# Joining neighbouring products of the second perceptron's first layer, wide matmuls ahead of narrow ones

### What does this kernel compute?

```python
def _moe_ref(x, w_in, w_out):            # first perceptron
    h = x @ w_in
    r = np.maximum(h, 0.0)
    return (r * r) @ w_out

def _moe2_ref(x, w_in, w_out):           # second perceptron
    h = x @ w_in
    g = np.where(h >= 1, h, np.where(h <= -1, 0.0, (h + 1) ** 2 / 4))
    return g @ w_out
```

### What does the change do?

From the second pair on, the first and second, third and fourth, and sixth and seventh product are done together: the wide matmuls of both, then the narrow matmuls of both. The waits of the second product of a couple stand ahead of its wide matmuls, thus ahead of the narrow ones of the first. Blocks of the output product keep their places between the couples. The first pair keeps the old order.

```diff
+TOGETHER = ((0, 1), (2, 3), (4,), (5, 6))
...
-            def product(t, i, par, p):
+            def begin_product(t, i, p):
 
                 n = pair_number(t, i)
-                of_w, of_x, bank, begins = PRODUCTS[p]
+                of_x = PRODUCTS[p][1]
...
-                for w in (HI, LO):
-                    for j in range(2):
...
-                last.then_inc(product_ready, 1)
+
+            def product_of(t, i, par, p, w):
+
+                of_w, of_x, bank, begins = PRODUCTS[p]
+                for j in range(2):
+                    if of_x[0] == "sum":
+                        moving = x_sum_split(of_x[1])[:, :, j, :]
+                    else:
+                        k, n_half = of_x[1:]
+                        moving = x_t[:, par, :, 2 * k + j, n_half * HALF:(n_half + 1) * HALF]
+                    if of_w[0] == "sum":
+                        weights = w_sums_in(i % 2)[:, j, w, of_w[1] * P:(of_w[1] + 1) * P]
+                    else:
+                        f = i + of_w[1] * SLICE_PAIRS
+                        weights = w_in[:, 2 * of_w[2] + j, w, f * P:(f + 1) * P]
+                    if w == HI:
+                        nc.tensor.matmul(banks[:, bank, :].rearrange("p (x n) -> p x n", x=2), weights, moving,
+                                         start=(begins and j == 0), stop=False, skip_group_check=True)
+                    else:
+                        last = nc.tensor.matmul(banks[:, bank, HALF:], weights, moving[:, HI, :], start=False,
+                                                stop=(j == 1), skip_group_check=True)
+                if w == LO:
+                    last.then_inc(product_ready, 1)
...
-                    for p in range(NP):
-                        product(t, i, par, p)
-                        for _ in range((EARLIER_BLOCKS if n > 0 else EARLIER_BLOCKS_AT_FIRST).get(p + 1, 0)):
+                    for together in TOGETHER if n > 0 else ((p,) for p in range(NP)):
+                        for p in together:
+                            begin_product(t, i, p)
+                            product_of(t, i, par, p, HI)
+                        for p in together:
+                            product_of(t, i, par, p, LO)
+                        for _ in range((EARLIER_BLOCKS if n > 0 else EARLIER_BLOCKS_AT_FIRST).get(together[-1] + 1, 0)):
                             down_block(*earlier(n), next(blocks))
```

### Where does the old version spend its time?

How to read it: one execution, slowest core, us unless ns; L and a number is a source line. 1 busy time by engine, 2 the same in 40 slices (tenths; PEclk the granted TensorE clock), 3 DMA queues, 4 the chain that set the end, 5 groups by cost and what they waited for, 6 DMA issues and landing times.

```text
span 1597.7 us, 26226 instructions
## 1 busy us (share of the span) xinstructions
PE 1585.9 (99%) x9582; PEld 1323.9 (83%) x9582; DVE 1090.6 (68%) x2044; ACT 762.4 (48%) x1722; POOL 249.3 (16%) x322
## 2 busy tenths in 40 slices
PE   8999999999999999999999999999999999999999
PEld 6888888888888888888887888888888888888887
DVE  5778776666767776663146777777777777777765
ACT  5564444444344444433455454545454545555543
POOL 5644031120404010000342000000000000000000
PEclk9999999999999999999999999999999999999999
DMA  9534132221313221200335353434353433444341
GB/s 195 142 87 119 34 113 53 71 83 44 119 24 106 54 80 34 67 15 16 130 96 181 106 159 102 144 98 158 106 158 106 133 119 120 131 132 132 106 132 54
DMA packets 174508, 162.11 MB, mean 101 GB/s; under 512 B 117280, under 2 KB 123424, under 8 KB 172080
## 3 DMA queue, kind: packets, MB, share of 16 engines
q0 software_dynamic: 44448, 96.54, 20.4%
q1 hardware_dynamic: 127280, 63.26, 14.3%
q10 hardware_dynamic: 2656, 0.66, 0.2%
HBM read 133.17 MB, written 27.26 MB: 100 GB/s over the span
## 4 chain that ended last, share of the span: by engine, by line
PE 98%; DVE 1%; DMA 0%; issue 0%; ACT 0%; POOL 0%; DVEq 0%; POOLq 0%
PE banks L709 25%; PE banks L705 25%; PE banks L635 24%; PE banks L689 14%; PE banks L692 7%; PE banks L805 1%; PE banks L817 1%; DMA w_in_split<-w_in_sums_split 0%; PE banks L763 0%; PE banks L646 0%; PE banks L793 0%; DVE prob_sum L1310 0%; DVE score_max L1284 0%; POOL w_out_split L505 0%; DVE prob_sum_inverse L1336 0%
## 5 line engine op out<-in xcount | busy, mean ns | idle before, releaser
L709 PE MATMUL banks<-w_out_split,hidden_split 128*128 128x512 f32 x1728 | 441.6, 391 | 1.1 <-DVE stage L1261 1.1
L705 PE MATMUL banks<-hidden_split,w_out_split 128*128 128x512 f32 x1728 | 418.4, 391 | 0.0
L635 PE MATMUL banks<-x_t_split,w_in_split 128*128 128x512 f32 x1716 | 409.2, 389 | 0.0
L705 PEld LDWEIGHTS banks<-hidden_split,w_out_split 128*128 128x128 f32 x1728 | 322.5, 188 | 67.5 <-issue 0.3
L635 PEld LDWEIGHTS banks<-x_t_split,w_in_split 128*128 128x128 f32 x1716 | 322.0, 188 | 66.7
L709 PEld LDWEIGHTS banks<-w_out_split,hidden_split 128*128 128x128 f32 x1728 | 303.8, 188 | 49.8 <-DVE stage L1261 1.5
L1060 ACT ACTIVATE banks<-banks 128x512 f32<-128x512 f32 x144 | 84.6, 587 | 378.1 <-PE banks L635 376.4
L1382 DVE TENSOR_TENSOR hidden_split<-banks,hidden_split 128x512 fp32r<-128x512 f32 x144 | 99.6, 692 | 210.8 <-ACT banks L1065 209.7
L1133 ACT COPY hidden_in_parts<-banks 128x512 f32<-128x512 f32 x288 | 169.0, 587 | 138.8 <-PE banks L692 137.3
L689 PE MATMUL banks<-x_t_split,w_in_split 128*128 128x512 f32 x720 | 225.4, 394 | 1.9 <-DMA w_in_split<-w_in_sums_split 1.9
L1457 DVE TENSOR_TENSOR hidden_in_parts<-banks,hidden_in_parts 128x512 f32<-128x512 f32 x216 | 149.4, 692 | 81.2 <-ACT hidden_in_parts L1133 57.0
(11 more groups left out here) (101 smaller groups left out, 1348.6 us busy)
## 6 DMA issues: line engine op xcount, KB each, us to landing
w_in_split<-w_in_sums_split POOLq DMA_DIRECT2D x72, 1024.0 KB, 5.5
mlp_out_t<-stage SPq DMA_DIRECT2D x9, 1024.0 KB, 3.9
v_and_probs_t<-mlp_out_t SPq DMA_DIRECT2D x9, 1024.0 KB, 4.8
shared<-in_q_dram SPq DMA_DIRECT2D x68, 128.0 KB, 3.0
shared<-in_k_dram SPq DMA_DIRECT2D x68, 128.0 KB, 3.2
v_and_probs_t<-in_v_dram SPq DMA_DIRECT2D x66, 128.0 KB, 3.3
w_in_sums_split<-stage POOLq DMA_DIRECT2D x16, 512.0 KB, 3.0
out_dram<-stage SPq DMA_DIRECT2D x8, 1024.0 KB, 6.5
```

The source lines that it names most:

```text
L635: last = nc.tensor.matmul(h_ps[:, bank, :], w_in[:, kt, w, cols], x_t[:, par, x, kt, :], start=(kt == 0 and w == HI and x == HI), stop=(kt ...
L705: last = nc.tensor.matmul(acc[:, j, :], w_out[:, of_w, w, cols], hid[:, half, x, :], start=first, stop=end)
L709: last = nc.tensor.matmul(acc[:, j, :], hid[:, half, w, cols], w_out[:, of_w, x, :], start=first, stop=end)
```

### How long did it take before?

| | before |
|---|---|
| median of 3 runs | 1601.95 us |
| profiled execution | 1599.54 us |
| its span | 1597.7 us |
| TensorE (PE) busy | 1585.9 us, 99% |
| its weight loads (PEld) busy | 1323.9 us, 83% |
| VectorE (DVE) busy | 1090.6 us, 68% |
| ScalarE (ACT) busy | 762.4 us, 48% |
| GpSimd (POOL) busy | 249.3 us, 16% |
| TensorE's share of the chain that ended last | 98% |

### Did it help?

Change in run time: +0.32%.

The changed kernel takes 1606.85 us (median of 13 runs, 1604.53 to 1608.85) against 1600.3 us for the kernel before, run beside it (median of 13, 1599.34 to 1603.6). The ratio is 1.0032, with a 95% interval of 1.0024 to 1.0039: slower by about 5.1 us (0.0032 x 1600.3). The medians lie further apart, 6.55 us, since the times of either kernel are spread over some 4 us; the lowest times lie 5.2 us apart.

What follows compares the result with a forecast made beforehand. TensorE, busy for 99% of the span, was taken as the bound of the second perceptron. Waits of 3.5 us less about 2 us of better rate gave 1603.5 us, range 1598.5 to 1610.

Steps and rivals of the forecast that it cites:

- as good as unchanged: Whole kernel: time within 0.3% of the kernel before, chance 0.58.
- slower by over 0.3%: Whole kernel: time more than 0.3% above the kernel before, chance 0.30.
- the better rate: TensorE, second perceptron: three of seven wide-narrow alternations go, at most 0.01 us per product, saving 0.03 us per pair, 2 us.
- the waits: Joined couples: first results come 0.455 us later, so later weight loads slip; 0 to 0.1 us per pair, likeliest 0.05, 3.5 us.
- the room of the first copy: ScalarE's copy of the first product: said to have more room than the third product's copy, for which the load slips about 0.1 us.
- the seventh product: Its load could start at 1210.25, VectorE's addition after its partner's wide pair ends at 1210.21: no slack, no clear stall.
- strongest way to slower: Joined couples: both waits bite in full, each 0.1 us; 71 pairs cost 14 us less the small gain: 1613 us.

### Why was the prediction right in its range and wrong in its steps?

The time lay inside the range, 1598.5 to 1610 us, and 3.35 us above the likeliest value of 1603.5. The ratio of 1.0032 stands at the edge between "as good as unchanged", which was given 0.58, and slower by over 0.3%, given 0.30. The interval reaches to both sides of that edge.

**Main cause: the order itself.** The kernel became slower mainly because four narrow matmuls in a row, and the wide ones behind them, run slower than two and two. With the same joined order, and the results that later products wait for made ready earlier by halving two copies and an addition, no weight load waited for them from the second pair on, and a pair still took 10.373 us against 10.333 before: 0.040 us per pair, 2.8 us in 71 pairs. The same halving in the old order left it at 10.333 us. The remaining 0.025 us per pair, 1.8 us, goes with the late loads, since it is gone when these results are ready earlier.

**Wrong in sign: the better rate.** The prediction expected fewer alternations of wide and narrow matmuls to save up to 0.03 us per pair, 2 us. It took the 0.01 us that a product takes beyond three wide matmuls for a cost that each alternation has. It hasn't: in the old order two products one after the other, with the three matmuls of the output product behind them, take 31 ns more than their columns are worth, and the fifth product, alone and with six behind it, 30 ns more. So the second alternation of the two was free, and taking it away could save nothing. Joined, the same two products take 43 ns more than their columns, measured to the end of the next wide pair: the four narrow matmuls in a row stand at 113, 119, 120 and 120 ns and draw the next wide ones out to 233, 236, 228, 232 and 231 ns. Three times a pair that makes the 0.040 us, a loss of 2.8 us instead of a gain of 2.

Why this is so is only in part shown. With narrow matmuls cut to 128 columns, weight loads follow each other every 108 to 112 ns and set the distance, and a matmul of 256 columns at half the wide one's 227 takes 113.5 ns. So a narrow matmul covers the load behind it with 2 to 5 ns to spare. (The Trainium skill, "TensorE: Matmul & The Clock Gate", section "Back-to-back issue gap", says that in a stream of loads and matmuls the spacing is set by both; the trace agrees: matmuls of 128 columns stand 110 to 113 ns apart in a run, like their loads, and only the first distance is 58 ns.) That in a run nothing makes up for a slip is argued, not shown, and neither load nor columns give the 119 to 120 ns. Why the wide ones behind are stretched as well is open. No simple count predicts it: with wide and narrow strictly in turn a pair took 10.40 us, more than with four in a row, so neither the longest run nor the number of changes is the rule.

**Right in kind, too large: the waits.** The prediction said that a joined couple's first result would come 0.455 us later, that the fifth product's load would therefore slip by about 0.1 us behind ScalarE's copy, and counted 0.05 us per pair, 3.5 us. The load starts 135 ns after the matmul ahead started, against 3 ns before. But its own matmul starts 100 ns after it and so still about on time; what is paid comes in the next matmuls. All waits together are worth 0.025 us per pair, 1.8 us: 0.017 by the loads of the third and fifth product, and 0.008 from the sixth product on.

**Wrong: the room of the first copy.** The prediction held that the copy behind the first product had more room than the one behind the third. It hadn't, and the trace of the kernel before says so:

```profile
1204.69 0.59 ACT L1133 COPY hidden_in_parts<-banks 128x512 f32<-128x512 f32 x1 [0.52 <-PE banks L692]
```

```profile
1205.65 0.41 PEld L689 LDWEIGHTS banks<-x_sums_split,w_in_split 128*128 128x128 f32 x2
```

Started 0.455 us later, this copy ends at 1205.73, 0.08 us after the third product's load starts in the kernel before, as much as was worked out for the fifth. In the changed kernel the third product's load starts 129 ns after the matmul ahead.

**Right, with a small price: the seventh product.** No slack and no clear stall was said. Its load starts 35 ns after the matmul ahead instead of 3, and its matmul stands at 226 ns, on time. The next distance is 235 ns, and from the sixth product to the end of the pair the changed kernel takes 0.008 us more than with the results ready earlier.

The sum of the prediction was +3.5 - 2 = +1.5 us. By the runs it is +1.8 + 2.8 = 4.6 us, of 5.1 us measured. That the time lay in the range is in part luck: a wait counted twice too dear made up for some of a gain that was a loss. (The prediction's strongest way to slower, both waits in full, adds up to 1601.95 + 14 - 2 = 1614 us, not 1613; nothing hangs on it.)

### What carries over to other kernels?

Where TensorE is busy all the time and each matmul brings its own weights, compare the matmul's own time with the distance at which loads can follow each other, before regrouping by width. Where the two are close, as here, regrouping can cost: two narrow ones at a time were better than one and than four, and which is best has to be measured. Before an alternation's removal is counted as a gain, compare a place with one and a place with two of them. Joining two products also delays the result of the first by the wide part of the second (0.455 us here); see which copy waits for it, and which weight load waits for the copy. Look for the cost in the distances between matmul starts, since a view of idle time shows none of it.

### What did the runs show of the hardware beyond what was expected?

- Weight loads of 128 columns follow each other every 108 to 112 ns at the closest. Halving the columns of a narrow matmul from 256 to 128 saved 10.5 ns of 57.
- A weight load that starts 129 to 135 ns after the start of the matmul ahead leaves its own matmul on time to within 10 ns of 227; one that starts 174 to 180 ns after it has a distance of 285 to 288 ns behind its matmul. The shortest median time from the start of a load to the recorded start of its matmul is 48 to 54 ns, less than half of the distance between loads, so a late load shows in the distance behind its matmul.
- Orders of the same 28 matmuls of a pair's products, all loads on time: 10.333 us a pair for two wide and two narrow, 10.373 for couples of four and four, 10.40 for one and one.
- TensorE's granted clock fell to half (1.2 instead of 2.4 GHz) for about 7 us, the last 5.4 of them behind a wait of 3.6 us for a transfer. Below are the stretch behind that wait, the 50 us around it, and the same 50 us of the kernel before, whose wait was 1.9 us and whose clock stayed:

```profile
853.30:858.60 5.30, 5.30 (x16) 4.43 (x17) 1.95 (x4) 1.63 (x3) 0.00 (x0) 0.50 0.45 150
```

```profile
850.00:900.00 50.00, 45.23 (x213) 37.32 (x214) 32.89 (x54) 22.40 (x39) 4.94 (x6) 0.93 0.43 134
```

```profile
850.00:900.00 50.00, 47.45 (x236) 39.71 (x237) 35.70 (x59) 24.88 (x44) 4.59 (x6) 1.00 0.46 140
```

The old order with the same halved copies and addition had a wait of 3.4 us there and a granted clock of 0.97 in the same stretch, so this is not the joined order's own. The spread of the times goes with the clock: of the changed kernel's runs, those with a mean granted clock of 1.000 took 1604.53 to 1605.13 us and those with 0.998 took 1608.26 to 1608.85. This is why the pairs were compared by their distances.
